# Scores in two matmuls per block, from the key row and the block maxima in place, without gathered key tiles

## The edit

POOL's copies and the tile `keys_t` are gone. Each block's scores are two matmuls with the same stationary queries: 94 columns straight from `k_t`, and 24 columns from `ksum_t`. What waited for POOL's copy of a unit (the reload of `k_t`, and the block maxima that overwrite `ksum_t`) now waits for that unit's scores. POOL's splitting of the first layer's weights, which was paced by the copies, now waits for the masks.

```diff
         def _(sp):
             def load_k(b, p):
                 if b > 0:
-                    sp.wait_ge(keys_ready, (b * GB - 1) * NP + p + 1)
+                    sp.wait_ge(scores_mm, (b * GB - 1) * NP + p + 1)
                     sp.wait_ge(ksum_done, (b - 1) * NP + p + 1)
                 sp.dma_start(k_t[p][:], kT[b, p]).then_inc(k_in[p], 16)
...
-            def gather_keys(u):
-
-                g, p = u // NP, u % NP
-                if u % (GB * NP) < NP:
-                    pool.wait_ge(ksum_done, (g // GB) * NP + p + 1)
-                if u >= KEY_BUFS:
-                    pool.wait_ge(scores_mm, u - KEY_BUFS + 1)
-                dst = keys_t[u % KEY_BUFS]
-                for i in range(2):
-                    w0 = win_start(2 * (g % GB) + i)
-                    nc.gpsimd.tensor_scalar(dst[:, i, NS:KC], k_t[p][:, w0:w0 + WIN], 1.0, 0.0, ALU.mult, ALU.add)
-                nc.gpsimd.tensor_scalar(dst[:, :, 0:NS], ksum_t[:, p, :].unsqueeze(1).broadcast_to([P, 2, NS]),
-                                        1.0, 0.0, ALU.mult, ALU.add).then_inc(keys_ready, 1)
-
...
-            for u in range(1, NP):
-                gather_keys(u)
             for u in range(NU):
-                if u + NP < NU:
-                    gather_keys(u + NP)
+                pool.wait_ge(masked, 2 * (u + 1))
                 if u % 8 == 3:
                     split_in(u // 8)
...
-                pe.wait_ge(keys_ready, u + 1)
+                if u % (GB * NP) < NP:
+                    pe.wait_ge(ksum_done, (g // GB) * NP + p + 1)
                 if u >= SCORE_BANKS:
                     pe.wait_ge(masked, 2 * (u - SCORE_BANKS + 1))
                 for i in range(2):
                     queries = q_t[g % 2][:, p, i, :, :].rearrange("r h q -> r (h q)")
-                    last = nc.tensor.matmul(s_bank(u, i), queries, keys_t[u % KEY_BUFS][:, i, :],
-                                            start=True, stop=True)
+                    w0 = win_start(2 * (g % GB) + i)
+                    nc.tensor.matmul(s_bank(u, i)[:, NS:KC], queries, k_t[p][:, w0:w0 + WIN], start=True, stop=True)
+                    last = nc.tensor.matmul(s_bank(u, i)[:, 0:NS], queries, ksum_t[:, p, :], start=True, stop=True)
                 last.then_inc(scores_mm, 1)
...
                 dve.wait_ge(k_in[p], 16 * (b + 1))
                 if b > 0:
-                    dve.wait_ge(keys_ready, (b * GB - 1) * NP + p + 1)
+                    dve.wait_ge(scores_mm, (b * GB - 1) * NP + p + 1)
                 nc.vector.tensor_reduce(ksum_t[:, p, :], k_t[p][:].rearrange("r (n k) -> r n k", k=BLOCK),
                                         AX_X, ALU.max).then_inc(ksum_done, 1)
```

More of the change, by code:

```diff
@@ L68, in attention_ffn @@
     SCORE_BANKS = 3
-    KEY_BUFS = 6
     STEPS = NT * C
@@ L107, in attention_ffn @@
             ksum_t = at("ksum_t", [P, NP, NS])
-            keys_t = [at(f"keys_t{i}", [P, 2, KC]) for i in range(KEY_BUFS)]
             q_t = [at(f"q_t{i}", [P, NP, 2, 2, QB]) for i in range(2)]
@@ L170, in attention_ffn @@
         vsum_sb = sem("vsum_sb")
-        keys_ready = sem("keys_ready")
         scores_mm = sem("scores_mm")
@@ L339, in _ @@
             assert steps[0] == MASK_STEPS
-            gather_keys(0)
             link(nc.gpsimd.memset(average[:], 1.0 / BLOCK))
```

## The program it belongs to

```python
k_sum = k.reshape(B, H, nb, 32, D).max(axis=3)          # nb = 24 blocks
v_sum = v.reshape(B, H, nb, 32, D).mean(axis=3)
scores_l = scale * q @ k.T, kept where |i - j| < 16, else -1e9
scores_s = scale * q @ k_sum.T + log(32)
a = softmax(concat([scores_l, scores_s], -1))
attn = a @ concat([v, v_sum], 2)
x = attn as (1536, 512)
x = (h * cos(h)) @ w_out1,               h = x @ w_in1
x = (h * tanh(log(1 + exp(h)))) @ w_out2, h = x @ w_in2
```

## Where the time went without the edit

| what | value |
|---|---|
| median of 3 runs | 714.5 us (713.33 to 714.55) |
| span of the profiled execution | 712.6 us |
| PE busy | 647.5 us (91%) |
| PE weight loads busy | 508.5 us (71%) |
| DVE busy | 508.5 us (71%) |
| ACT busy | 288.6 us (41%) |
| POOL busy | 299.8 us (42%) |
| attention | the first 157 us or so |

### Its profile

The page is one execution under the profiler, slowest core; times in us unless marked ns, Lnnn a source line. Parts: engine busy times, 40 slices in busy tenths (PEclk is TensorE's granted clock), DMA queues, the critical chain, the costliest instruction groups (busy, mean ns, idle before and its releaser), DMA issues.

```text
span 712.6 us, 8805 instructions
## 1 busy us (share of the span) xinstructions
PE 647.5 (91%) x3000; PEld 508.5 (71%) x3000; DVE 508.5 (71%) x949; ACT 288.6 (41%) x617; POOL 299.8 (42%) x384
## 2 busy tenths in 40 slices
PE   5677678789999979999999996899999999999996
PEld 2454356667777868888888885688888888888884
DVE  4344555448887887777888885877777777777775
ACT  2335354433334343333433335444445444454443
POOL 4533453318994222222689995422222222222221
PEclk9668676579999999999999999899999999999999
DMA  6445333323320000000123321000001000010001
GB/s 221 141 106 158 101 98 107 103 66 88 90 74 16 1 0 1 1 0 1 59 79 96 93 74 30 16 0 2 0 1 60 0 1 1 0 60 0 1 1 59
DMA packets 41996, 35.73 MB, mean 50 GB/s; under 512 B 14544, under 2 KB 30928, under 8 KB 41952
## 3 DMA queue, kind: packets, MB, share of 16 engines
q1 hardware_dynamic: 41952, 35.17, 16.7%
HBM read 30.83 MB, written 3.15 MB: 48 GB/s over the span
## 4 chain that ended last, share of the span: by engine, by line
PE 44%; DVE 22%; issue 10%; DMA 7%; ACT 7%; SPq 5%; POOL 2%; POOLq 0%; ACTq 0%
PE ps L504 19%; DMA q_t<-q_t_dram 7%; PE ps L463 6%; PE ps L464 6%; PE ps L465 6%; DVE tmp_b L737 6%; DVE tmp_a L733 4%; DVE tmp_b L735 3%; ACT tmp_b L606 3%; DVE g_raw L721 3%; DVE tmp_b L739 3%; ACT tmp_b L604 3%; PE ps L419 3%; POOL g_lo L383 2%; SPq L243 2%
## 5 line engine op out<-in xcount | busy, mean ns | idle before, releaser
L383 POOL TENSOR_TENSOR g_lo<-g_raw,g_hi 128x512 fp32r<-128x512 f32 x95 | 126.4, 1331 | 302.7 <-ACT g_hi L581 290.3
L463 PE MATMUL ps<-x_hi,win_hi 128*128 128x512 f32 x384 | 151.6, 395 | 0.0
L464 PE MATMUL ps<-x_lo,win_hi 128*128 128x512 f32 x384 | 150.9, 393 | 0.0
L465 PE MATMUL ps<-x_hi,win_lo 128*128 128x512 f32 x384 | 150.9, 393 | 0.0
L620 ACT ACTIVATE tmp_a<-tmp_b,bias_two 128x512 f32<-128x512 f32 x48 | 34.8, 725 | 146.0 <-DVE tmp_b L766 146.0
L751 DVE TENSOR_SCALAR tmp_b<-tmp_b 128x512 f32<-128x512 f32 x48 | 51.3, 1068 | 58.6 <-ACT tmp_b L616 58.6
L504 PE MATMUL ps<-wout_hi,g_hi 128*128 128x512 f32 x188 | 75.3, 400 | 10.9 <-DVE x_lo L713 8.4
L463 PEld LDWEIGHTS ps<-x_hi,win_hi 128*128 128x128 f32 x384 | 72.3, 188 | 16.5
L465 PEld LDWEIGHTS ps<-x_hi,win_lo 128*128 128x128 f32 x384 | 72.4, 188 | 16.3
L464 PEld LDWEIGHTS ps<-x_lo,win_hi 128*128 128x128 f32 x384 | 72.4, 189 | 15.9
L604 ACT ACTIVATE tmp_b<-tmp_b 128x512 f32<-128x512 f32 x48 | 30.4, 633 | 127.8 <-DVE tmp_b L739 127.8
(11 more groups left out here) (71 smaller groups left out, 1105.9 us busy)
## 6 DMA issues: line engine op xcount, KB each, us to landing
stage_in<-w_in_dram SPq DMA_DIRECT2D x32, 256.0 KB, 2.7
stage_out<-w_out_dram SPq DMA_DIRECT2D x32, 256.0 KB, 2.6
v_win<-v_dram SPq DMA_DIRECT2D x24, 188.0 KB
k_t<-k_t_dram SPq DMA_DIRECT2D x8, 384.0 KB, 7.7
q_t<-q_t_dram SPq DMA_DIRECT2D x24, 128.0 KB, 5.7
v_rows<-v_dram SPq DMA_DIRECT2D x12, 256.0 KB, 5.9
out_dram<-stage_out SPq DMA_DIRECT2D x6, 256.0 KB, 2.0
out_dram<-stage_in SPq DMA_DIRECT2D x6, 256.0 KB, 2.5
```

The source lines that it names most:

```text
L383: nc.gpsimd.tensor_tensor(g_lo[m % 3][:], g_raw[m % 2][:], g_hi[m % 3][:].bitcast(F32), ALU.subtract).then_inc(g_lo_done, 1)
L463: nc.tensor.matmul(dst, win_hi[c][:, k, :], x_hi[t][:, k, :], start=(k == 0), stop=False)
L464: nc.tensor.matmul(dst, win_hi[c][:, k, :], x_lo[t][:, k, :], start=False, stop=False)
L465: last = nc.tensor.matmul(dst, win_lo[c][:, k, :], x_hi[t][:, k, :], start=False, stop=(k == KD - 1))
```

## Forecast, written ahead of the run

Attention, the first 157 us, was taken as paced in turns by PE and the query transfers. The sum was 714.5 - 1 (copies) + 8 (split) + 7 (reload) = 728.5 us, range 717 to 742.

## Timing with the edit

Slower: a run takes 3.3% more time than it did.

The changed kernel takes 737.8 us (736.0 to 742.4), the kernel before in the same comparison 714.5 us (713.3 to 716.1): a ratio of 1.033, with a 95% interval from 1.029 to 1.037, so 23 us more.

What follows compares the result with a forecast made beforehand.

Steps and rivals of the forecast that it cites:

- both causes: In attention: about 8 us more for two narrow matmuls per block, and 7 us net for the later reload of the keys.
- POOL's copies were hardly on the path: Start of attention: PE waited 6.1 us for the copies in all; taking them away gives perhaps 1 us.
- The split costs 8 us: Attention scores on PE: two narrow matmuls per block repeat the query load, about 24 x 0.35 = 8 us more.
- the last 12 units run back to back: End of attention: 12 units without waits, counted with some 12 earlier ones at about 0.35 us more each.
- The reload's net slip is 7 us: Sixth group: the key reload waits for its scores, delaying its last scores and the queue behind; 7 us net.
- the earlier landing of the sixth group's queries: Sixth group's transfers: without four key rows beside them, its queries land a few us earlier.
- The strongest rival: Attention: waits hide the doubled matmuls, PE's 5.06 us gap takes the reload; 713 us; faster by over 0.2% given 0.06.

## Review

### Why the prediction was right in its direction and short in its size

The changed kernel was forecast at 728.5 us, slower, between 717 and 742; it took 737.8. Direction and both causes held; their sum was 14 us where 23 were measured. The main cause of the outcome is a pair. With the second matmul per block put into the kernel before and nothing else, it took 726.2 us against 716.5. With the late reload of the keys and one matmul per block, it took 727.7 us against the same 716.5. The two make 21 of the 23 us by the medians and 18 by the ratios; what remains is within the intervals of the times and stays open.

**POOL's copies were hardly on the path, worth 1 us at most.** That they were off the path held, but not even the 1 us shows. PE's wait for them was at the start, and without them PE waits there as long for the first queries; the first line is the kernel before, the second the changed one:

```profile
6.06 1.18 PE L419 MATMUL ps<-keys_t,q_t 128*128 128x118 f32 x4 [6.06 <-POOL keys_t L321]
6.19 0.71 PE L400 MATMUL ps<-k_t,q_t 128*128 128x94 f32 x2 [6.19 <-DMA q_t<-q_t_dram]
```

With the second matmul in place and nothing for the reload to wait for, the kernel took 726.3 us without the copies and 726.2 with them. POOL has 36 us less to do and the kernel is slower.

**The split costs 8 us.** The total was near, 8 to 10 us measured, but by luck: the price of a unit was too low, and too little was taken off for hiding. The prediction reckoned a matmul instruction's time as the columns loaded plus the columns streamed, from two rows of one shape at two paces, which cannot tell a cost per column from a fixed one. It had 0.2 us more per unit at the fast pace of PE and 0.4 at the slow one. The timeline has twice that. At the slow pace, in the kernel before:

```profile
131.62 1.21 PE L419 MATMUL ps<-keys_t,q_t 128*128 128x118 f32 x4
132.62 0.64 PE L428 MATMUL ps<-ident,probs 128*118 128x128 f32 x2
...
133.81 1.21 PE L419 MATMUL ps<-keys_t,q_t 128*128 128x118 f32 x4
```

and in the changed one:

```profile
133.33 0.74 PE L400 MATMUL ps<-k_t,q_t 128*128 128x94 f32 x2
133.87 0.52 PE L401 MATMUL ps<-ksum_t,q_t 128*128 128x24 f32 x2
134.21 0.72 PE L400 MATMUL ps<-k_t,q_t 128*128 128x94 f32 x2
134.72 0.52 PE L401 MATMUL ps<-ksum_t,q_t 128*128 128x24 f32 x2
135.06 0.66 PE L409 MATMUL ps<-ident,probs 128*118 128x128 f32 x2
...
136.28 0.74 PE L400 MATMUL ps<-k_t,q_t 128*128 128x94 f32 x2
```

From the first score matmul to the transposes it takes 1.00 us before and 1.73 after, so 0.73 us more, and a whole unit 2.19 and 2.95. At full clock a unit takes 1.24 us before (101.31 to 102.55) and 1.64 after (77.33 to 78.97), so 0.40 more. The durations overlap, so the starts are to be compared, not the busy times. Over the 24 units behind the reload 0.76 us each makes 18 us, and 5 us more were lost because six of these units ran at full clock before and none after. But the stretch grew only from 62.7 to 70.7 us. Before, PE stood in it for 15 us, nearly all of it ahead of the first value matmuls of each group, and the longer work fills those waits. The prediction had the last 12 units run back to back; in the kernel before PE stood 3.04, 0.95 and 2.98 us in them. Two errors, one up and one down, came out near the measured sum.

The Trainium skill (TensorE: Matmul & The Clock Gate, LDWEIGHTS (loading the stationary operand)) says that a weight load's time goes by the columns of the stationary operand. These rows fit that but do not test it, as both shapes load the same 128 columns: a pair of 24-column instructions still takes 0.34 us from start to start (133.87 to 134.21), where a pair of 94-column ones takes 0.54 (133.33 to 133.87), so a quarter of the moving columns costs over 60% of the time.

**The reload's net slip is 7 us.** This is the term that was mis-sized: it came to 11 to 14 us. The late reload alone cost 11 us. Two sets of key rows, which take the wait away, gave back 13.5 us: 9.8 us were left over the kernel before timed beside them, where the changed kernel was 23.3 us over its own. The prediction named both streams, VectorE waiting for key rows between masks and the ordered queue holding what stands behind them, but summed them as one short delay and set the earlier landing of the sixth group's queries against it. What it did not follow round is that the two feed each other. A key row waits for its unit's scores; those scores stand behind transposes that wait for a normalising; that stands in VectorE's order behind the maxima of an earlier key row, which wait for that row to land. So the four rows were issued one behind the other for 12.35 us (4.24 before), and only then came the value windows, 24 us later than before (93.49 against 69.88 us; 7 us of this unit 20 itself was late), whose transfers PE then stood 12.8 us for. In the kernel before the value windows had been issued ahead of unit 20's scores:

```profile
69.88 3.15 SPq L239 DMA_DIRECT2D v_win<-v_dram  x2
```

The stretch from unit 20 to unit 24 took 15.0 us before, 27.2 with the late reload alone and 27.9 in the changed kernel. The strongest rival, that PE's old gap would take the reload in, was wrong for the same reason: the gap was itself a wait for what now stands behind the reload, and it grew.

In the changed kernel, moving only the key rows behind the next queries in the queue gave 736.3 us, and moving only VectorE's block maxima three units later gave 735.3, both still 20 us over the kernel before; the two together gave 726.1. Each stream was enough to hold most of the loss alone, which only the run with both shows.

### What to carry to other kernels

When a copy is taken away, ask which buffer it released early: here the copies ran up to four units ahead, and so let the key rows be refilled 10 us sooner (62.76 against 72.31 us with the late reload alone, and 80.07 with the second matmul as well). Follow the new, later release through every in-order stream that waits for it, the DMA queue and VectorE alike, because what stands behind the wait in the stream is delayed whether or not it has to do with the buffer; and when moving one such wait gains nothing, move the other with it before dropping the cause. Splitting a small matmul so as to read its operands in place repeats the weight load and whatever else an instruction costs however narrow it is: here a 24-column instruction took 0.17 us at half clock, a 94-column one 0.27.

### What the runs showed of the hardware that was not expected

PE's granted clock stayed at half, 1.2 GHz, through 71 us in which the profile shows PE busy nearly without a break. The second column is the length of the stretch, then come busy times (instructions) of PE, weight loads, VectorE, ScalarE and POOL, the granted clock, the DMA share and GB/s; this is the changed kernel:

```profile
106.00:150.00 44.00, 43.88 (x269) 37.36 (x270) 20.34 (x102) 17.23 (x73) 5.66 (x6) 0.50 0.33 93
150.00:177.00 27.00, 27.00 (x166) 22.57 (x167) 13.12 (x69) 11.11 (x47) 3.77 (x4) 0.50 0.34 96
```

The kernel before was granted more on average over the same first stretch, although PE was busy less:

```profile
106.00:150.00 44.00, 33.22 (x232) 26.22 (x232) 22.50 (x119) 20.27 (x84) 15.67 (x41) 0.63 0.38 111
```

In the changed kernel the rise came only with the first layer's 512-column matmuls. In the kernel before PE rose to full pace without any of those: the scores that start at 93.93 us take 0.70 us, after three units at half pace. The Trainium skill (TensorE: Matmul & The Clock Gate, What's actually happening) says that the clock is throttled by default and activity releases it; in these rows, an engine that the profile calls busy was not released. With the split alone the clock was 0.50 from 89 to 150 us, with the late reload alone 0.65 from 98 to 150 us, so the lower clock goes with the split and is part of its price; the six units that lost full clock behind the reload make some 5 us by the estimate above, and it was not measured by itself.

Ahead of the reload the clock differed between executions whose program is alike up to there. From 40 to 79 us it was 0.52 in the changed kernel's trace, and 0.62 with the block maxima moved later; unit 20 began at 78.97 and 75.24 us. With the second matmul alone, the two shortest of five runs (721.5 and 721.9 us) had a mean clock of 0.909, the others (726.2 to 727.4) 0.898 to 0.905. So a few us between the times of two of these kernels need not be the effect of an edit.

A 94-column fp32 matmul was no faster than a 118-column one: two of its instructions take 0.54 us from start to start where four of 118 columns take 1.00. The order of wide and narrow matmuls may play a part; it was not tried.
